# Linear attention with two expert layers: four buffers for the loaded heads, and another order on the load queue

### Which function is being tuned?

```python
def phi(x):
    proj = x @ w_phi                                  # 64 -> 128 features
    proj = proj - max(abs(proj), axis=-1)
    return concatenate([exp(proj), exp(-proj)], -1)
q_p, k_p = phi(q), phi(k)
kv  = einsum('bhsf,bhsd->bhfd', k_p, v)
num = einsum('bhsf,bhfd->bhsd', q_p, kv)
den = einsum('bhsf,bhf->bhs', q_p, sum(k_p, axis=2)) + 1e-06
x = num / den                                         # 4608 tokens x 512
x = moe(x, w_gate, w_output_gate, w1, w2)             # 8 experts, best one per token
out = moe2(x, w_gate, w1, w2)
```

### What does the change do?

The heads get four buffers (`qk` with `HP` = 4 places) with a semaphore each, in place of two. The load loop runs over four pairs: for each pair j it waits for kv of pair j, issues the values of pair j + 2, then waits until pair j is projected and issues the heads of pair j + 4. Heads of the first four pairs are issued ahead of the loop. The empty rows of layer 0 come after the first turn of the loop, those of layer 1 after the second, the weight pieces after turns three to six (the first of them has its turn under `1 + l`). GpSimd waits for the empty rows of layer 1 after it has filled layer 0, where before it waited for both at once.

```diff
-        qk = sba("qk", [P, 2, 2, S])
+        qk = sba("qk", [P, HP, 2, S])
...
-            def load_pairs(first, last):
-                with sp.Fori(first, last) as two:
-                    for par in range(2):
-
-                        sp.wait_ge(s_proj[0], two * 2 + (par - 1))
-                        sp.wait_ge(s_proj[1], two * 2 + (par - 1))
-                        load_qk(two * 2 + par, par)
-                        sp.wait_ge(s_kv, two * 2 + (par - 1))
-                        load_v(two * 2 + par, par)
+            def load_four(first, last):
+
+                with sp.Fori(first, last) as four:
+                    for c in range(HP):
+                        sp.wait_ge(s_kv, four * HP + (c + 1))
+                        load_v(four * HP + (c + 2), c % 2)
+                        sp.wait_ge(s_proj[0], four * HP + (c + 1))
+                        sp.wait_ge(s_proj[1], four * HP + (c + 1))
+                        load_qk(four * HP + (c + 4), c)
...
             load_v(0, 0)
             load_v(1, 1)
-            pairs_loaded = 1
-            load_pairs(pairs_loaded, pairs_loaded + 2)
-            pairs_loaded += 2
+            load_qk(2, 2)
+            load_qk(3, 3)
+            load_four(0, 1)
             sp.wait_ge(s_made, MADE)
             for l in range(2):
                 for e in range(E):
                     for t in range(1, 2 if e else 4):
                         sp.dma_start(routed[l][...], nobody_row[:, :]).then_inc(s_pre[l], 16)
-                load_pairs(pairs_loaded, pairs_loaded + 1)
-                pairs_loaded += 1
+                load_four(1 + l, 2 + l)
             for c in range(PIECES):
-                load_pairs(pairs_loaded, pairs_loaded + 2)
-                pairs_loaded += 2
+                if c > 0:
+                    load_four(2 + c, 3 + c)
                 load_piece(sp, c, 0, 0)
-            load_pairs(pairs_loaded, HEADS // 4)
+            load_four(2 + PIECES, B - 1)
+            for j in range(HEADS // 2 - 2, HEADS // 2):
+                sp.wait_ge(s_kv, j - 1)
+                load_v(j, j % 2)
...
             pool.wait_ge(s_pre[0], 16 * (E + 2))
-            pool.wait_ge(s_pre[1], 16 * (E + 2))
...
             send_fill(0)
+            pool.wait_ge(s_pre[1], 16 * (E + 2))
...
-                    ahead = (1 - par, b * (HP // 2) + ((p + 1) // 2 + 1))
+                    ahead = ((p + 1) % HP, b + (p + 1) // HP + 1)
```

More of the change, by code:

```diff
@@ L46, in build_program @@
     RT = (S + P - 1) // P
+    HP = H // 2
     FULL = S // P
@@ L216, in build_program @@
         s_warm = sem("s_warm")
-        s_qk = [[sem(f"s_{n}{i}") for i in range(2)] for n in ("q", "k")]
+        s_qk = [[sem(f"s_{n}{i}") for i in range(HP)] for n in ("q", "k")]
         s_v = [sem(f"s_v{i}") for i in range(2)]
@@ L281, in build_program @@
         block = ctx.enter_context(nc.Block())
-        HP = H // 2
         BLOCKS = BANK // P
@@ L335, in _, with load_qk @@
         def _(sp):
-            def load_qk(i, par):
+            def load_qk(i, buf):
                 for which in (K_, Q_):
-                    sp.dma_start(qk[:, par, which, :], qk_in[which, bass.ds(i * P, P), :]).then_inc(s_qk[which][par], 16)
+                    sp.dma_start(qk[:, buf, which, :], qk_in[which, bass.ds(i * P, P), :]).then_inc(s_qk[which][buf], 16)
             def load_v(i, par):
@@ L1072, in _, with project @@
             t_ = nc.tensor
-            def project(which, i, par, loads, steps=range(RT + 1)):
+            def project(which, i, buf, loads, steps=range(RT + 1)):
                 start = isinstance(i, int) and i == 0
                 if steps[0] == 0:
-                    wait_alone(pe, s_qk[which][par], loads * 16)
+                    wait_alone(pe, s_qk[which][buf], loads * 16)
                     if which == 0 and not start:
@@ L1093, in project @@
                     for head, out_t, tokens in parts:
-                        last = t_.matmul(out_t, qk[HALVES[head], par, which, tokens], w_sb[HALVES[head], :], start=True, stop=True)
+                        last = t_.matmul(out_t, qk[HALVES[head], buf, which, tokens], w_sb[HALVES[head], :], start=True, stop=True)
                 if steps[-1] == RT:
```

### What does the profiler show before the change?

How to read it: one execution, slowest core, us unless ns; L and a number is a source line. 1 busy time by engine, 2 the same in 40 slices (tenths; PEclk the granted TensorE clock), 3 DMA queues, 4 the chain that set the end, 5 groups by cost and what they waited for, 6 DMA issues and landing times.

```text
span 1400.6 us, 38078 instructions
## 1 busy us (share of the span) xinstructions
PE 1314.9 (94%) x14833; PEld 1170.9 (84%) x14834; DVE 785.1 (56%) x1629; ACT 498.4 (36%) x733; POOL 188.2 (13%) x169
## 2 busy tenths in 40 slices
PE   7999889889858999999999999979999999999996
PEld 6878778678748989898889889969889889998985
DVE  5777667668766464637574664454355454355332
ACT  3545435435533233323443252232244331133111
POOL 1000110110334010101110101031111111010100
PEclk9999999999978999999999999989999999999998
DMA  4553342443325145152345151161342451234211
GB/s 120 167 165 111 126 140 81 129 137 81 100 91 203 51 145 173 41 165 87 106 157 165 33 165 47 30 236 55 114 161 82 161 169 57 88 118 148 60 32 37
DMA packets 128241, 158.84 MB, mean 113 GB/s; under 512 B 54028, under 2 KB 101260, under 8 KB 119952
## 3 DMA queue, kind: packets, MB, share of 16 engines
q1 hardware_dynamic: 116560, 124.01, 29.0%
q0 software_dynamic: 11440, 33.25, 6.2%
q10 hardware_dynamic: 144, 0.15, 0.0%
HBM read 118.72 MB, written 43.70 MB: 116 GB/s over the span
## 4 chain that ended last, share of the span: by engine, by line
PE 90%; issue 3%; DVE 3%; DMA 1%; ACT 1%; POOL 1%; SPq 0%; DVEq 0%; POOLq 0%; ACTq 0%
PE ps L1246 11%; PE ps L1248 10%; PE ps L1247 10%; PE ps L1260 10%; PE ps L1261 10%; PE ps L1262 10%; PE ps L1094 7%; PE ps L1155 5%; PE ps L1123 4%; PE ps L1106 3%; PE ps L1139 1%; PE ps L1118 1%; PE ps L1215 1%; PE ps L1151 1%; PE ps L1223 1%
## 5 line engine op out<-in xcount | busy, mean ns | idle before, releaser
L1246 PE MATMUL ps<-xT_hi,w_hi 128*128 128x256 f32 x1184 | 342.5, 289 | 22.1 <-DVE xT_lo L968 21.4
L1247 PE MATMUL ps<-xT_hi,w_lo 128*128 128x256 f32 x1184 | 336.9, 285 | 0.0
L1248 PE MATMUL ps<-xT_lo,w_hi 128*128 128x256 f32 x1184 | 336.8, 284 | 0.0
L629 ACT ACTIVATE hT_hi<-ps 128x512 fp32r<-128x512 f32 x148 | 88.4, 597 | 498.5 <-PE ps L1248 498.5
L1246 PEld LDWEIGHTS ps<-xT_hi,w_hi 128*128 128x128 f32 x1184 | 228.8, 193 | 26.4 <-issue 22.6
L980 DVE SCALAR_TENSOR_TENSOR hT_lo<-ps,hT_hi 128x512 fp32r<-128x512 f32 x148 | 102.1, 690 | 263.6 <-ACT hT_hi L629 258.2
L1260 PE MATMUL ps<-w_hi,hT_hi 128*128 128x512 f32 x592 | 232.4, 393 | 0.0
L1261 PE MATMUL ps<-w_lo,hT_hi 128*128 128x512 f32 x592 | 230.7, 390 | 0.0
L1262 PE MATMUL ps<-w_hi,hT_lo 128*128 128x512 f32 x592 | 230.3, 389 | 0.0
L1247 PEld LDWEIGHTS ps<-xT_hi,w_lo 128*128 128x128 f32 x1184 | 228.9, 193 | 0.9
L1248 PEld LDWEIGHTS ps<-xT_lo,w_hi 128*128 128x128 f32 x1184 | 228.8, 193 | 0.0
(11 more groups left out here) (174 smaller groups left out, 1697.7 us busy)
## 6 DMA issues: line engine op xcount, KB each, us to landing
w_raw<-w SPq DMA_DIRECT2D x64, 1024.0 KB, 6.8
xs<-routed SPq DMA_DIRECT2D x156, 128.0 KB, 3.1
qk<-qk_in SPq DMA_DIRECT2D x64, 288.0 KB, 3.5
vv<-v_in SPq DMA_DIRECT2D x32, 256.0 KB, 3.2
routed<-nobody_row SPq DMA_DIRECT2D x20, 264.0 KB, 3.6
v_last<-v_last_in SPq DMA_DIRECT2D x32, 64.0 KB, 2.8
xs<-routed SPq DMA_DIRECT2D x24, 64.0 KB, 3.4
out<-ys,id_i POOLq DMA_INDIRECT x44
```

What stands on the lines that cost most here:

```text
L629: a.activation(hT_hi[:, 2 * q:2 * q + 2, 0:w * P], h_block(q, w), ACT.Relu).then_inc(s_HThi[l], 1)
L1246: t_.matmul(o, hi[:, k, cols], xT_hi[:, k, 0:w * P], start=(k == 0), stop=False)
L1247: t_.matmul(o, lo[:, k, cols], xT_hi[:, k, 0:w * P], start=False, stop=False)
L1248: last = t_.matmul(o, hi[:, k, cols], xT_lo[:, k, 0:w * P], start=False, stop=(k == KT - 1))
```

### What were the times without the change?

| | |
|---|---|
| median of 3 runs | 1404.42 us (1400.61 to 1405.02) |
| profiled execution, its own time | 1402.35 us |
| its span | 1400.6 us |
| TensorE busy | 1314.9 us (94%) |
| VectorE busy | 785.1 us (56%) |
| ScalarE busy | 498.4 us (36%) |
| GpSimd busy | 188.2 us (13%) |
| chain that ended last | PE 90%, issue 3%, DVE 3%, DMA 1%, ACT 1%, POOL 1% |
| attention stage, by the lines that run in it | about 0 to 390 us |

### What was predicted before the run?

The prediction took TensorE to bound the attention stage. From 1404.4 us it added 2.7 for the return at pair 8 and took off 0.6 near the stage's end: 1406.5 us, range 1400 to 1412.

### Did it help?

New time over old: 1.0039, so close to no change.

| | before | after |
|---|---|---|
| median, 15 runs each | 1402.61 us (1400.61 to 1405.37) | 1407.58 us (1405.63 to 1413.95) |
| after / before | | 1.0039, 95% interval 1.0029 to 1.0050 |
| profiled execution, its own time | 1402.35 us | 1405.98 us |
| its span | 1400.6 us | 1404.3 us |

By the ratio the change costs 5.5 us (4.1 to 7.0, the ratio times 1402.61). The runs after also spread over 8.3 us, those before over 4.8. The profiled execution after is one of the shorter ones of its kernel: its span is 3.7 us longer than that of before, so its trace shows less of the loss than the median has.

A forecast was written before the change was run, and what follows sets the result against it.

The forecast's parts named there:

- within 0.3%: Whole kernel: the time after the change stays within 0.3% of the time before; chance 0.48.
- heads that are asked for earlier take away no wait: TensorE's projections in the attention stage: they never wait for loaded heads, so asking a pair earlier removes no wait.
- the five waits of 3 to 7 us at the start of every batch: TensorE's batch loop, pairs 8, 12, 16, 20, 24: 26.4 us of issue waits, read as fetches of loop code.
- the four later returns stay as they were: Loop returns at pairs 12, 16, 20, 24: heads and weight piece swap queue places; 0, give or take 1 us each.
- the empty rows on the return at pair 8: Loop return at pair 8: 2.6 MB of empty-row writes land on it, from 3.1 to about 5.8 us, 2.7 more.
- the traffic around these returns: TensorE's five loop returns: the change moves the DMA traffic around them; no size was given for traffic elsewhere in the loop.
- something comes back near the end: End of the attention stage: last heads no longer load beside the 5.29 us row scatter; about 0.6 us back.
- the slow way that was named: Pair 8's return waits until all 2.6 MB are written, then TensorE restarts at a lower clock: about 1410 us.

### Why was the prediction right in part?

1406.5 us were forecast and 1407.58 measured; as a difference, 2.1 us were forecast and 5.5 (4.1 to 7.0) measured. That the times lie only 1.1 us apart is in part luck: the forecast set out from 1404.42, a median of three runs, which is 1.8 us above the median of 15 (1402.61) that the change is measured against. The likeliest outcome by the forecast's chances, within 0.3% (0.48), is not what was measured, if only just: the ratio is 1.0039 (1.0029 to 1.0050).

The main cause of the loss is a term that the forecast did not have: values and heads that load in one burst delay TensorE's code in the middle of its loop's body. With the empty rows back in their old place the kernel was still 3.6 us slower than before (1.7 to 5.6).

**Right: heads that are asked for earlier take away no wait.** Before the change no projection of TensorE waited for heads. With the four buffers and the old order and moments of the loads the kernel took 0.9999 of the time before (0.9990 to 1.0008): the buffers neither gain nor cost.

**Right in kind: the five waits of 3 to 7 us at the start of every batch are the return of TensorE's loop, which has to load its code.** With a loop of twice the body the waits at three of the five returns became 1.3 us, 1.5 us and nothing, and the kernel took 12.6 us less. The Trainium skill, "Runtime: NRT & Kernel Launch", section "Instruction fetch mechanics", says that an engine fetches its code in blocks of 16 KiB by DMA, sequentially and ahead, and that a taken branch to code outside its buffer has to wait for the fetch. The trace agrees: the instruction queue's 79 packets hold 1.29 MB, 16 KB each, and TensorE stands at the return.

**Right: the four later returns stay as they were.** 0 was forecast, give or take 1 us each, since heads and weight piece only change places in the queue. In the two traces the four took 23.3 us before and 22.8 after.

**Mis-sized: the empty rows on the return at pair 8.** 2.7 us were forecast for the move of 2.6 MB of empty rows. In the changed kernel's trace that return grew from 3.11 to 5.21 us and was followed by a slow clock, as forecast. But with the rows moved alone the return grew by 1.3 us to 4.40, and the kernel took 1.3 us more (-0.3 to 2.7; the forecast is the end of that interval). And with the rows put back in the changed kernel the return still took 4.16 us, so not all of its growth is theirs.

**Wrong: the sum looked at the loop's returns alone.** "What the change does move is the traffic around these returns" was the step that failed. Inside the loop's body it put the traffic at nothing, without a reason. Values and heads now go out in one burst right after the sum over keys, TensorE's next code block comes late, mostly at the end of that burst, and TensorE runs out of instructions in the middle of a projection. With the rows put back, so that the order and moment of values, heads and weight pieces differed, the kernel was 3.6 us slower than before (1.7 to 5.6), against 1.3 us for the rows; the two add up to 4.9 of the 5.5 us, though their intervals overlap. The weight pieces are not it: the five waits inside projections in that kernel's trace come 34 us or more after the last one was issued.

How it goes is seen at pair 14 with the rows put back: values and heads load from 178 to 182.5 us without a gap, the code block begins to load at 182.47 and is through at 183.43, TensorE breaks off at 183.41 and goes on at 184.85, 2.4 us after the block began. The block began 0.9 us ahead of its use where 2.4 were needed, which makes the 1.44 us of the wait. In the changed kernel the same place in the loop's body, at pair 6, stood for 0.70 us: block from 77.84, break at 79.36, on again at 80.06, 2.2 us after the block began. With the four buffers kept and the heads held back by 2 us the block began at the end of the values alone and loaded into the gap, 4.1 us ahead of the same place (176.15, and 179.44 plus 0.82), and nothing stood.

It takes both, the burst and its moment. With values and heads in one burst 2 us later the kernel took 1.0008 of the time before (0.9999 to 1.0017), with the heads early and the values behind a gap 1.0002 (0.9993 to 1.0011); in both traces the waits for code that stand out are the loop's five returns. My reading is that the block is asked for about when the early burst runs, and is then held up by it; the moment of the request is not in a trace, so that part is argued from where the blocks begin. With the late burst the block began at 176.8 us at pair 14, ahead of the burst, which fits.

**Came about in another way: something comes back near the end.** 0.6 us were forecast from a row scatter that no longer shares the DMA engines with heads. In the changed kernel's trace the 2.1 us that TensorE stood for ScalarE behind that scatter are gone, but TensorE had been late by 5.2 us at that point: part of the delay was absorbed, nothing was won.

**Did not happen: the slow way that was named**, about 1410 us, in which the return waits until all the rows are written: TensorE went on at 107.12 us with the DMA engines at 388 GB/s from 107 to 109 us.

### What carries over to other kernels?

A wait that the profile names issue and that lies inside a run of instructions without a semaphore was here a wait for code, and code comes by DMA beside the data. When loads are moved that nobody waits for, look at where the instruction queue's packets begin before and after, inside loop bodies as well as at their returns, and leave a gap between bursts where one falls. A deeper buffer whose loads were never waited for had nothing to win here, and won nothing (0.9999 of the time, 0.9990 to 1.0008). Where an engine's loop returned at a cost of 3 to 7 us each, fewer turns of a longer body were worth more than any order of the loads that was tried: 12.6 us.

### What did the runs show of the hardware?

A code block's packet took about 1 us where nothing else was in its way, and TensorE went on 1.2 to 1.6 us after the packet's end. That held in all eight waits inside projections, three in the changed kernel's trace and five with the rows put back: 183.43 and 184.85 us, for one. So a block had to begin 2.2 to 2.5 us ahead of its use, and more where its packet was slowed. The changed kernel's wait at 131.82 us is such a case: the packet began at 128.62 us, in the middle of a burst, and took 2.3 us (23.8% of 16 engines over the 0.6 us from 128.4 us on):

```profile
q8 instruction: 1, 0.02, 23.8%
```

The DMA engines being full did not by itself hold the code back until the traffic ended: at pair 8's return, with 380 GB/s in flight, most of it empty-row writes, the return took 2.1 us longer and did not wait for their end. In the short burst of reads (values and heads, under 5 us) some blocks began only at its very end, others within it. What decides that is not settled by these runs; the blocks' own requests are not seen.

The Trainium skill, "Runtime: NRT & Kernel Launch", section "Instruction fetch mechanics", calls the cost of crossing from one block of code to the next mostly hidden. So it was before the change, where the only waits named issue of TensorE's projections were the five at the returns; with a burst in the wrong place it was 0.3 to 1.4 us in up to five crossings of one execution. How many there are seems to differ from run to run: the kernel with the rows put back spread over 11.9 us (1403.45 to 1415.31), where with the old moments of the loads it spread over 4.3 (1400.73 to 1405.07).
